# Order of the three fp32r passes of a split matrix product: high-high, low-high, high-low

### Which function is being tuned?

```python
N, C, F = 6016, 256, 2048
qn = q / (norm(q, axis=1) + 1e-6)            # q, k, v: (1, N, C)
kn = k / (norm(k, axis=1) + 1e-6)
a = softmax(kn.T @ qn / tau)                 # (C, C)
x = v @ a                                    # (N, C)
h = x @ w_in                                 # (N, F)
y = (h * clip(h + 3, 0, 6) / 6) @ w_out      # (N, C)
h2 = y @ w2_in
out = (max(h2, 0) ** 2) @ w2_out
```

### What does the change do?

The second and the third pass change places. The operands, the number of matmuls, the waits and the signal on the last pass stay. Before, the first two passes had the same stationary operand `w_hi`, and the moving operands went high, low, high. After, the first two passes have the same moving operand `x_hi`, and the stationary ones go high, low, high.

```diff
             def three_passes(dst, w_hi, w_lo, x_hi, x_lo, first, final):
 
                 nc.tensor.matmul(dst, w_hi, x_hi, start=first, stop=False)
-                nc.tensor.matmul(dst, w_hi, x_lo, start=False, stop=False)
-                return nc.tensor.matmul(dst, w_lo, x_hi, start=False, stop=final)
+                nc.tensor.matmul(dst, w_lo, x_hi, start=False, stop=False)
+                return nc.tensor.matmul(dst, w_hi, x_lo, start=False, stop=final)
```

### What does the profiler show before the change?

One profiled execution on the slowest core, in us unless ns is written; L12 is line 12 of the kernel. 1 busy time (PEld: TensorE's weight loads), 2 busy tenths in 40 slices (PEclk: granted clock), 3 DMA queues, 4 the chain that ended last, 5 costly groups with the idle time before them and its releaser, 6 DMA issues.

```text
span 1124.0 us, 13582 instructions
## 1 busy us (share of the span) xinstructions
PE 1114.9 (99%) x4882; PEld 921.3 (82%) x4882; DVE 578.0 (51%) x846; ACT 505.7 (45%) x865; POOL 0.8 (0%) x7
## 2 busy tenths in 40 slices
PE   8999999999999999999999999999999999999998
PEld 7888788888888888888888888888888888888887
DVE  6886445454454444544545445544445445454443
ACT  6675444444443444434444444444444444443443
POOL 0000000000000000000000000000000000000000
PEclk9999999999999999999999999999999999999999
DMA  9641000100100100100000010010010010000000
GB/s 359 249 150 38 1 1 1 37 0 0 37 0 0 37 0 0 37 0 0 13 23 0 0 37 0 0 37 0 0 37 0 0 37 0 0 18 1 0 19 19
DMA packets 13393, 33.28 MB, mean 30 GB/s; under 512 B 1216, under 2 KB 5568, under 8 KB 13376
## 3 DMA queue, kind: packets, MB, share of 16 engines
q1 hardware_dynamic: 13376, 33.05, 8.3%
HBM read 26.88 MB, written 6.17 MB: 29 GB/s over the span
## 4 chain that ended last, share of the span: by engine, by line
PE 98%; DVE 1%; DMA 1%; ACT 0%; SPq 0%; issue 0%
PE ps L368 32%; PE ps L366 32%; PE ps L367 32%; PE ps L348 3%; DMA k_sb<-in_k 1%; DVE norms L579 0%; DVE y_lo L610 0%; ACT y_hi L481 0%; DVE s_sb L584 0%; DVE top L587 0%; SPq L257 0%; DVE v_raw L659 0%; ACT s_sb L467 0%; DVE aT_lo L549 0%; PE ps L342 0%
## 5 line engine op out<-in xcount | busy, mean ns | idle before, releaser
L508 ACT ACTIVATE u<-ps 128x502 f32<-128x502 f32 x384 | 226.6, 590 | 589.1 <-PE ps L368 589.1
L634 DVE SCALAR_TENSOR_TENSOR u<-ps,u 128x502 f32<-128x502 f32 x192 | 130.7, 681 | 267.5 <-ACT u L508 267.4
L549 DVE TENSOR_TENSOR g_lo<-u,g_hi 128x502 fp32r<-128x502 f32 x384 | 258.8, 674 | 8.2 <-ACT g_hi L518 8.2
L631 DVE SCALAR_TENSOR_TENSOR u<-u,ps 128x502 f32<-128x502 f32 x192 | 130.1, 678 | 240.8 <-ACT u L508 240.0
L518 ACT ACTIVATE g_hi<-u 128x502 fp32r<-128x502 f32 x384 | 236.7, 616 | 0.3 <-PE ps L368 0.3
L368 PE MATMUL ps<-g_hi,w2o_lo 128*128 128x502 f32 x384 | 152.0, 396 | 0.0
L368 PE MATMUL ps<-g_hi,wo_lo 128*128 128x502 f32 x384 | 151.5, 394 | 0.0
L366 PE MATMUL ps<-g_hi,wo_hi 128*128 128x502 f32 x384 | 149.7, 390 | 1.0 <-DVE y_lo L610 1.0
L366 PE MATMUL ps<-v_hi,aw_hi 128*128 128x502 f32 x384 | 150.7, 392 | 0.0
L368 PE MATMUL ps<-v_hi,aw_lo 128*128 128x502 f32 x384 | 150.5, 392 | 0.0
L367 PE MATMUL ps<-g_lo,w2o_hi 128*128 128x502 f32 x384 | 150.4, 392 | 0.0
(11 more groups left out here) (79 smaller groups left out, 845.4 us busy)
## 6 DMA issues: line engine op xcount, KB each, us to landing
v_raw<-in_v SPq DMA_DIRECT2D x12, 502.0 KB, 3.7
out_y<-y_sb SPq DMA_DIRECT2D x11, 502.0 KB, 3.3
q_sb<-in_q SPq DMA_DIRECT2D x10, 512.0 KB, 11.4
k_sb<-in_k SPq DMA_DIRECT2D x10, 512.0 KB, 12.5
w_raw<-in_w_out SPq DMA_DIRECT2D x8, 512.0 KB, 6.4
wi_raw<-in_w_in SPq DMA_DIRECT2D x4, 512.0 KB, 13.3
w_raw<-in_w_in SPq DMA_DIRECT2D x4, 512.0 KB, 4.3
q_sb<-in_q SPq DMA_DIRECT2D x2, 256.0 KB, 8.8
```

The source lines that it names most:

```text
L508: nc.scalar.activation(u[:, f % UB, :], ps[:, H0 + f % HB, 0:TB], ACT.Relu, bias=3.0 if kind == "A" else 0.0).then_inc(u_ready, 1)
L549: return nc.vector.tensor_tensor(out_, in_, hi.bitcast(F32), ALU.subtract)
L631: ins = nc.vector.scalar_tensor_tensor(out=u[:, f % UB, :], in0=u[:, f % UB, :], scalar=6.0, in1=h, op0=ALU.min, op1=ALU.mult)
L634: ins = nc.vector.scalar_tensor_tensor(out=u[:, f % UB, :], in0=h, scalar=0.0, in1=u[:, f % UB, :], op0=ALU.max, op1=ALU.mult)
```

### How fast was the old version?

| what | value |
|---|---|
| time, median of three runs | 1127.64 us |
| span of the profiled execution | 1124.0 us |
| PE (matmul) busy | 1114.9 us, 99%, 4882 instructions |
| PEld (weight load) busy | 921.3 us, 82%, 4882 instructions |
| DVE busy | 578.0 us, 51% |
| ACT busy | 505.7 us, 45% |
| chain that ended last | PE 98%; by line L368 32%, L366 32%, L367 32% |
| granted TensorE clock, mean | 1.000 |

### Did it help?

The edit hardly moved the run time (-0.39%).

The kernel with the new order takes 1121.75 us (median of six runs, 1121.54 to 1123.84), the kernel before 1126.99 us in the same comparison. The ratio is 0.9961, with a 95% interval of 0.995 to 0.9972: faster by 0.39%, or 5.2 us. The runs of both kernels fall into a lower and an upper group about 2 us apart, three and three of the kernel before and four and two of the kernel after, so the two medians do not stand at the same place in them: group against group, the change is 4.5 us (1126.11 to 1121.65) and 4.0 us (1127.64 to 1123.69). The forecast was no change, 1127.3 us.

A forecast was written before the change was run, and what follows sets the result against it. The prediction took TensorE, busy for 99% of the span, to bound the kernel. Its terms summed to 1127.6 + 0 us; it forecast 1127.3 us, with a range of 1125.3 to 1129.3 us.

The forecast's parts named there:

- TensorE bounds the kernel: Whole kernel: TensorE's matmuls are busy for 99% of the span and never idle in the main loop.
- no wait moves: Three-pass products: use waits for g_lo ahead of all passes, buffers are freed as before, the 1.0 us y_lo wait stays.
- a repeated stationary or moving operand is worth nothing by itself: Three-pass matmuls: weights are loaded for every pass, all 502 columns streamed each time, so neither repeat saves anything.
- the distances between starts: Three-pass matmuls: 230 ns between successive passes and to the next product, with the same or new weights.
- 1127.6 + 0 us: Whole kernel: 1127.6 us before, with 0 us added by the reordering.
- The way to be slower that it named: Same-weight pairs: a second load a few ns cheaper; 1536 pairs at 5 ns add 7.7 us, about 1135 us; 7% slower.
- 8% to a time over 0.2% faster: Whole kernel: 8% chance of over 0.2% faster, beside 85% within 0.2% and 7% slower by over 0.2%.

### Why was the prediction wrong: three distances of 0.23 us were taken for all?

**What was right.** It said that TensorE bounds the kernel, that matmuls and weight loads stay 4882 each, and that no wait moves. All three held: TensorE is 99% busy before and after, and its wait for y_lo was 1.0 us before and 1.1 us after. It also said that a repeated stationary or moving operand is worth nothing by itself. That held where it could be seen by itself: with all streamed rows at the same offset in SBUF, the on-chip memory that TensorE reads from, the old order took 1100.11 us and the new one 1100.82 us.

**The step that failed.** It took the distances between starts, 230 ns from the first to the second pass, 230 from the second to the third and 230 to the next product, read from three pairs rounded to 10 ns, for the distance of every matmul in either order. From there it went to a sum of 1127.6 + 0 us with a range of 2 us to either side. The distances in fact run from 220 to 256 ns in a fixed pattern, which the order of the passes changes, and 4608 matmuls turn 1 ns into 4.6 us. The mean fell by 0.84 ns, from 229.12 to 228.28 ns, which makes 3.9 us over 4656 matmuls, and the time came to 1121.75 us, outside the range of 1125.3 to 1129.3 us. The way to be slower that it named, 5 ns lost on each of 1536 pairs that no longer repeat the weights, 7.7 us in all, did not come. It gave 8% to a time over 0.2% faster and named no way to it.

**The main cause.** The reordering changed which rows of SBUF TensorE streams one after the other. In this kernel the rows of v, y and g, the moving operands, were 2008 bytes apart and so began at differing offsets, and the distance between two matmuls hangs on where the rows lie and on the matmuls around. The gain of 3.9 us over the 4656 matmuls belongs to the meeting of this order and this layout:

- With the rows padded to 2016 bytes (v, y) and 2048 bytes (g), the old order took 1117.86 us and the new order 1124.44 us. The effect of the order turned from 5.2 us less to 6.6 us more.
- With all rows padded to 2048 bytes and starting at the same offset modulo 2048, TensorE started 1345 matmuls in 300 us with either order (1312 and 1315 in the kernels before and after), 223.55 ns each on the mean. The order no longer did anything, although it changed the sequence of the weights just as before, so that sequence alone is not what costs.
- With the new order only in the products that make a hidden tile, the kernel took 1121.28 us, and the untouched products that use the tiles still gave 2.9 us, 1.8 us of it between two of their own matmuls: a distance hangs on the sequence around it.

Which way a given layout tips was foretold by none of the theories, only that the order's effect would change with it.

**What it was not.** Not the values, since ten blocks of other data took TensorE the same 87.97 us each. Not how busy the two other engines are: with 43% more busy time on both in the loop (147.1 to 210.7 us on VectorE, 129.4 to 185.3 us on ScalarE, in 300 us) the time was 1126.88 us, against 1126.09 us of the kernel before beside it. The Trainium skill, in SBUF — State Buffer, section "SBUF: two separate sides", says that TensorE, ScalarE and VectorE's own ports never wait on one another. That run agrees: TensorE took 87.97 us for a block with and without the added work. Not the clock, which is 1.00 in the windows of both kernels.

**What stays open.** Why a row's offset costs time, which bits of the offset count, and whether the offset of the row itself or its relation to the weights' offset does it, stays open and was not tried: in the aligned kernels, those with all rows at one offset, the rows start 128 bytes past a multiple of 2048, and all the large weight tensors do so too. In the padded kernels all rows of g began alike as well, 1856 bytes past a multiple of 2048, and their products stood at 226.4 to 226.9 ns; from that the aligned kernels were expected at 1115 us, and they took 1100 us. So beginning alike is not the whole of it. The paddings also moved the tiles u, which ScalarE and VectorE write and read; the run with added work put more accesses elsewhere and does not exclude a conflict at certain addresses. There is also a dependence on more than the addresses and order of a matmul's own operands. The 48 matmuls of 512 columns that fold the attention into the weights were the same, in the same places, in the kernel before and in the padded kernel with the old order, and without the first distance, which follows a wait, they stood about 229 ns apart in one and 233 ns in the other. No run here explains that. It is 0.2 us in all, and the differences between the kernels stand in every run: 1116.67 to 1119.26 us for the padded kernel with the old order and 1099.57 to 1102.42 us for the aligned one, against 1125.1 to 1128.16 us for the kernel before.

The Trainium skill, in TensorE: Matmul & The Clock Gate, section "Back-to-back issue gap", gives N / 2.4 + 2.5 ns for the isolated gap at full clock, an estimate of 211.7 ns for 502 columns. The distances here, in a stream of weight loads and matmuls, are all longer: the best mean is 223.55 ns, the shortest single one 220 ns, and the kernel before has a mean of 229.12 ns. For these matmuls the measured distances decide.

### What carries over to other kernels?

Where TensorE is busy without a break and still off its best rate, compare the number of matmuls started in equal windows, not their durations: 1312, 1315 and 1345 in 300 us showed here what a busy share of 99% hid. Before trying orders of passes, try rows of the streamed operands padded so that they all begin at the same offset: here, in one kernel and at one offset, that gave 26 us of 1126 us, and the reordering 5 us that another layout turned into a loss of 6.6 us. When thousands of equal operations set the time, a forecast of "no change" needs their distance to a tenth of a ns or a range that admits a few us.

### What did the runs show that was not expected?

- Padding 2008-byte rows to 2048 bytes and starting them alike took the kernel from 1126.09 to 1100.11 us, 2.4%, with TensorE's operations unchanged and in either order.
- TensorE's starts repeat almost to the ns: ten turns of the loop took 87.972 to 87.974 us each, and again so in another kernel with two more operations for each tile on the other engines.
- Single distances of 254 to 256 ns, followed by one of about 236 ns, come mostly at every fourth hidden tile, in the first of g's four buffers, in the layout with rows 2008 bytes apart. Two other orders (the new one only where the tiles are made; high-low, high-high, low-high everywhere) have 2 of them where the old order has 142, without any padding.
